# Attention with a top-32 mask and two gated MLPs on one core: the mask by a steep ramp on ScalarE, and half of the weight splits inside the first MLP unit

## What was changed

- The mask: instead of a compare and multiply on VectorE after the exponential, ScalarE computes `Prelu(scale * score - scale * kth)` with a slope of 1e30 below zero, and then the exponential of that with the bias `scale * kth - scale * max`; the sum comes from the exponential's accumulator. The two biases are made by GpSimd after the last top-k pass.
- The weight chunks of the first MLP: seven of the sixteen are split ahead of it, the other nine are split straight into the ring while the first unit uses them.
- For the even ones of the first 16 tiles the lo part of the transposed tile is made on VectorE from PSUM.
- DMA issues for the raw weights and the kept splits move from SyncE's queue to ScalarE's, the w1 and w2 splits go by half rows, and every position of the orders is set anew.

```diff
+STEEP = 1.0e30
...
+AHEAD_CHUNKS = 7
+UNIT0 = [7, 8, 9, 0, 10, 1, 11, 2, 12, 3, 13, 4, 14, 5, 15, 6]
...
+def is_direct(n):
+    return n < FC1 and UNIT0[n] >= AHEAD_CHUNKS
+
+
+def chunk_fill(i):
+
+    return i if i < AHEAD_CHUNKS else AHEAD_CHUNKS + UNIT0.index(i)
...
+def on_vector(t):
+
+    return t < 16 and t % 2 == 0
...
-M0 = 9.372
+M0 = 9.886
...
-TOP_SPAN = 0.879
+TOP_SPAN = 0.802

 LAG = {
...
 }
...
+def chunk_at(i, part):
+
+    if i < AHEAD_CHUNKS + 3:
+        return LAG["WS"] + LAG["WS_PACE"] * (i + 0.5 * part)
+    return MLP_AT["HY"[part], 0, chunk_fill(i) - AHEAD_CHUNKS - 3] + LAG["WS_LATE"]
...
@@ sync
...
             def load_win(n):
-                u, f = divmod(n, FC1)
-                place = (FC1 + n) % 3
-                if n < 3:
-                    sp.wait_ge(win_kept[place], 16 * kept_by(FC1 + n - 3))
-                else:
-                    sp.wait_ge(h_ready, n - 2)
-                if u == 0:
-                    sp.wait_ge(win_kept[f % 3], 16 * kept_by(f))
+                place = (AHEAD_CHUNKS + n) % 3
+                w_place_free(sp, AHEAD_CHUNKS + n, 0)
+                w_kept(sp, n, win_kept)
+                c = UNIT0[n] if n < FC1 else n % FC1
                 sp.dma_start(win[:, place].rearrange("p a n -> p (a n)").bitcast(F32),
-                             win_split[f]).then_inc(win_loaded[place], 16)
+                             win_split[c]).then_inc(win_loaded[place], 16)
...
@@ gpsimd
...
+                elif kind == "BOUNDS":
+                    s = op[1]
+                    pool.wait_ge(topk_step, 14 * s + 14)
+                    if s >= 2:
+                        pool.wait_ge(masked, 2 * s - 2)
+                    nc.gpsimd.tensor_scalar(bounds[:, s % 2], top[:, s % 2, :, 0:TOPK:TOPK - 1], -SCALE, None,
+                                            ALU.mult).then_inc(bounds_ready, 1)
+                    pool.wait_ge(bounds_ready, s + 1)
+                    if s >= 2:
+                        pool.wait_ge(probs_ready, 2 * s - 2)
+                    nc.gpsimd.tensor_tensor(shift[:, s % 2, :], bounds[:, s % 2, :, 0], bounds[:, s % 2, :, 1],
+                                            ALU.subtract).then_inc(bias_ready, 1)
+                    before = (bias_ready, s + 1)
...
-                elif kind == "LO":
+                elif kind == "LO" and not on_vector(op[1]):
                     t = op[1]
                     cols = slice(P * (t % 2), P * (t % 2) + P)
                     pool.wait_ge(p_rounded, t + 1)
                     nc.gpsimd.tensor_tensor(pT[:, KCH:2 * KCH, cols], p_raw[:, t % 2, :, :],
-                                            pT[:, 0:KCH, cols].bitcast(F32), ALU.subtract).then_inc(p_split, 1)
-                    before = (p_split, t + 1)
+                                            pT[:, 0:KCH, cols].bitcast(F32), ALU.subtract).then_inc(p_split[t % 2], 1)
+                    before = (p_split[t % 2], t // 2 + 1)
...
@@ scalar
...
+                elif kind == "WSK":
+                    i = op[1]
+                    place = chunk_fill(i) % 3
+                    act.wait_ge(w_ready[0], i + 1)
+                    nc.scalar.dma_start(win_split[i], win[:, place].rearrange("p a n -> p (a n)").bitcast(F32)).then_inc(win_kept[place], 16)
+                    act.wait_ge(w_ready[1], i + 1)
+                    nc.scalar.dma_start(wout_split[i], wout[:, place].rearrange("p a n -> p (a n)").bitcast(F32)).then_inc(wout_kept[place], 16)
+                    if i + 2 < FC1:
+                        load_raw(i + 2)
...
+                elif kind == "MASK":
+
+                    t = op[1]
+                    s, lane = divmod(t, 2)
+                    act.wait_ge(bias_ready, s + 1)
+                    if t >= 4:
+                        act.wait_ge(transposed, t - 3)
+                    nc.scalar.activation(probs[:, t % 4, :], scores[:, t % 4, :], ACT.Prelu,
+                                         bias=bounds[:, s % 2, lane, 1:2], scale=SCALE, alpha=STEEP).then_inc(masked, 1)
                 elif kind == "EXP":
                     t = op[1]
                     s, lane = divmod(t, 2)
-                    act.wait_ge(max_ready, s + 1)
-                    if t >= 4:
-                        act.wait_ge(transposed, t - 3)
-                    nc.scalar.activation(probs[:, t % 4, :], scores[:, t % 4, :], ACT.Exp,
-                                         bias=neg_max[:, s % 2, lane:lane + 1], scale=SCALE).then_inc(exp_ready, 1)
+                    act.wait_ge(masked, t + 1)
+                    if s >= 2:
+                        act.wait_ge(den_ready, s - 1)
+                    nc.scalar.activation(probs[:, t % 4, :], probs[:, t % 4, :], ACT.Exp, bias=shift[:, s % 2, lane:lane + 1],
+                                         accum_out=den[:, s % 2, lane:lane + 1]).then_inc(probs_ready, 1)
                 elif kind == "EV":
                     t = op[1]
-                    s = t // 2
+                    s, lane = divmod(t, 2)
                     act.wait_ge(transposed, t + 1)
-                    if t >= 2:
-                        act.wait_ge(p_split, t - 1)
                     if s:
+                        act.wait_ge(p_split[lane], s)
                         act.wait_ge(pv_ready, s)
-                    cols = slice(P * (t % 2), P * (t % 2) + P)
-                    nc.scalar.copy(p_raw[:, t % 2, 0:KCH - 1], ps_t[:, :, :])
-
-
-                    nc.scalar.copy(p_raw[0:D, t % 2, KCH - 1].bitcast(F32R), ps_tail)
-                    nc.scalar.copy(p_raw[D:P, t % 2, KCH - 1], ps_tail)
+                    cols = slice(P * lane, P * lane + P)
+
+                    if on_vector(t):
+                        nc.scalar.copy(pT[0:D, 2 * KCH - 1, cols], ps_tail)
+                    else:
+                        nc.scalar.copy(p_raw[:, lane, 0:KCH - 1], ps_t[:, :, :])
+                        nc.scalar.copy(p_raw[0:D, lane, KCH - 1], ps_tail)
+                        nc.scalar.copy(p_raw[D:P, lane, KCH - 1], ps_tail)
...
@@ vector
...
-                elif kind == "NEG":
-                    s = op[1]
-                    dve.wait_ge(topk_step, 14 * s + 2)
-                    if s >= 2:
-                        dve.wait_ge(exp_ready, 2 * s - 2)
-                    nc.vector.tensor_scalar(neg_max[:, s % 2, :], top[:, :, 0], -SCALE, None, ALU.mult).then_inc(max_ready, 1)
-                elif kind == "KEEP":
-                    t = op[1]
-                    s, lane = divmod(t, 2)
-                    dve.wait_ge(topk_step, 14 * s + 12 + lane + 1)
-                    dve.wait_ge(exp_ready, t + 1)
-                    nc.vector.scalar_tensor_tensor(probs[:, t % 4, :], scores[:, t % 4, :], top[:, lane, TOPK - 1:TOPK],
-                                                   probs[:, t % 4, :], ALU.is_ge, ALU.mult,
-                                                   accum_out=den[:, s % 2, lane:lane + 1]).then_inc(probs_ready, 1)
...
+                elif kind == "LO":
+                    t = op[1]
+                    cols = slice(P * (t % 2), P * (t % 2) + P)
+                    dve.wait_ge(p_rounded, t + 1)
+                    nc.vector.tensor_tensor(pT[:, KCH:2 * KCH - 1, cols], ps_t[:, :, :], pT[:, 0:KCH - 1, cols].bitcast(F32),
+                                            ALU.subtract)
+                    nc.vector.tensor_tensor(pT[D:P, 2 * KCH - 1, cols], ps_tail, pT[D:P, KCH - 1, cols].bitcast(F32),
+                                            ALU.subtract).then_inc(p_split[t % 2], 1)
...
@@ tensor
...
+                        if on_vector(t - 1):
+                            pe.wait_ge(p_split[(t - 1) % 2], (t - 1) // 2 + 1)
...
+                    place = (AHEAD_CHUNKS + n) % 3
+                    if is_direct(n):
+                        pe.wait_ge(w_ready[0], UNIT0[n] + 1)
+                    else:
+                        pe.wait_ge(win_loaded[place], 16 * load_count(n))
```

More of the change, by code:

```diff
@@ L37, with kept_count, load_count @@
 NG, NR = 4, 5
+AHEAD_CHUNKS = 7
[4 more added lines that the diff above has]
+    return i if i < AHEAD_CHUNKS else AHEAD_CHUNKS + UNIT0.index(i)
+def kept_count(i):
+    return sum(1 for j in range(i + 1) if (chunk_fill(j) - chunk_fill(i)) % 3 == 0)
+def load_count(n):
+    return sum(1 for m in range(n % 3, n + 1, 3) if not is_direct(m))
+def on_vector(t):
+    return t < 16 and t % 2 == 0
 W34_PARTS = 4
@@ L143, in pe_order @@
         for part in range(W34_PARTS):
-            out.append((0.6 + 0.75 * m + 0.19 * part, ("W34", m, part)))
+            out.append((LAG["W34"] + LAG["W34_PACE"] * (m + part / W34_PARTS), ("W34", m, part)))
     return sorted(out, key=lambda o: o[0])
+def chunk_at(i, part):
+    if i < AHEAD_CHUNKS + 3:
+        return LAG["WS"] + LAG["WS_PACE"] * (i + 0.5 * part)
+    return MLP_AT["HY"[part], 0, chunk_fill(i) - AHEAD_CHUNKS - 3] + LAG["WS_LATE"]
 def weight_steps():
[L149 to L153, removed]
```

(109 more changed lines are left out.)

141 lines of the change are left out of this document (44 added, 97 removed), and 14 rows, old and new, of the table LAG.

## What the kernel has to compute

```python
scores = scale * np.matmul(q, k.transpose(0, 1, 3, 2))      # q, k, v: 4 x 8 x 576 x 64
kth = np.partition(scores, -32, axis=-1)[..., -32:-31]
scores = np.where(scores >= kth, scores, -1e9)
attn = np.exp(scores - scores.max(-1, keepdims=True))
attn = attn / (attn.sum(-1, keepdims=True) + 1e-9)
x = np.matmul(attn, v)                                       # laid out as 2304 x 512
h = x @ w_in                                                 # 512 x 2048
x2 = (h * (1 / (1 + np.exp(-h)))) @ w_out                    # 2048 x 512
out = ((x2 @ w1) * (x2 @ w2) @ w3) @ w_out2                  # 512 x 1024 twice, 1024 x 1024, 1024 x 512
```

## Where the time went without the edit

| what | us |
|---|---|
| median of 3 runs | 1191.87 (1189.11 to 1192.12) |
| profiled execution, its own time | 1189.89 |
| profiled execution, span | 1188.1 |
| TensorE busy (PE) | 1083.1 (91%) |
| VectorE busy (DVE) | 1020.4 (86%) |
| GpSimd busy (POOL) | 737.0 (62%) |
| ScalarE busy (ACT) | 713.8 (60%) |

### Profiler output for the unedited kernel

The page is one execution under the profiler, slowest core; times in us unless marked ns, Lnnn a source line. Parts: engine busy times, 40 slices in busy tenths (PEclk is TensorE's granted clock), DMA queues, the critical chain, the costliest instruction groups (busy, mean ns, idle before and its releaser), DMA issues.

```text
span 1188.1 us, 24154 instructions
## 1 busy us (share of the span) xinstructions
PE 1083.1 (91%) x7968; PEld 1001.6 (84%) x7968; DVE 1020.4 (86%) x2258; ACT 713.8 (60%) x1769; POOL 737.0 (62%) x723
## 2 busy tenths in 40 slices
PE   3788468999999999999899999999999999999998
PEld 2344358898998999989899999898999999999997
DVE  4689899999988999999989999999999999995110
ACT  3467566666765676666666666666666666664321
POOL 4689677767775566677765656777555655654211
PEclk9889779999999999999999999999999999999999
DMA  9999858877996499679965996799559946963862
GB/s 270 369 400 345 312 156 310 312 208 219 358 344 240 152 328 322 206 225 371 367 204 180 330 323 205 235 366 365 177 180 334 328 137 237 329 234 114 332 241 101
DMA packets 130491, 319.84 MB, mean 269 GB/s; under 512 B 14400, under 2 KB 44096, under 8 KB 130368
## 3 DMA queue, kind: packets, MB, share of 16 engines
q1 hardware_dynamic: 130368, 318.30, 78.3%
HBM read 272.63 MB, written 45.61 MB: 268 GB/s over the span
## 4 chain that ended last, share of the span: by engine, by line
PE 33%; DVE 33%; issue 11%; DMA 10%; SPq 6%; POOL 4%; ACT 4%; ACTq 0%; POOLq 0%; DVEq 0%
DVE rest L729 12%; DVE top L727 9%; DMA wout<-wout_split 6%; DVE probs L742 5%; PE ps_h L916 4%; PE ps_h L918 4%; PE ps_h L917 4%; PE ps_x L855 3%; PE ps_s L829 2%; PE ps_t L842 2%; DMA win<-win_split 2%; DVE gate L771 2%; PE ps_y L929 2%; PE ps_y L931 2%; PE ps_y L930 2%
## 5 line engine op out<-in xcount | busy, mean ns | idle before, releaser
L727 DVE MAX8 top<-rest 128x8 f32<-128x576 f32 x432 | 308.7, 750 | 0.0
L577 POOL TENSOR_TENSOR g_lo<-gate,g_hi 128x256 fp32r<-128x256 f32 x216 | 172.8, 800 | 205.7 <-ACT g_hi L694 204.8
L565 POOL TENSOR_TENSOR pT<-p_raw,pT 128x640 fp32r<-128x640 f32 x144 | 227.1, 1580 | 40.9 <-ACT pT L654 40.8
L729 DVE MATCH_REPLACE8 rest<-top,rest 128x576 f32<-128x576 f32 x288 | 212.5, 746 | 0.0
L558 POOL TENSOR_SCALAR probs<-probs,rden 128x576 f32<-128x576 f32 x144 | 107.7, 749 | 137.0 <-DVE rden L756 136.4
L900 PE MATMUL ps_y<-g_hi,wout 128*128 128x256 f32 x576 | 167.9, 292 | 10.9 <-DMA wout<-wout_split 10.5
L916 PE MATMUL ps_h<-x_hi,w_hi 128*128 128x256 f32 x576 | 166.0, 288 | 3.7 <-DVE x_lo L784 3.7
L881 PE MATMUL ps_h<-x_hi,win 128*128 128x256 f32 x576 | 166.7, 289 | 2.9 <-DVE gate L771 1.5
L742 DVE SCALAR_TENSOR_TENSOR probs<-scores,top,probs 128x576 f32<-128x576 f32 x144 | 160.8, 1144 | 8.1 <-ACT probs L637 8.1
L694 ACT CAST g_hi<-gate 128x256 fp32r<-128x256 f32 x216 | 88.5, 410 | 126.9 <-DVE gate L771 83.0
L902 PE MATMUL ps_y<-g_hi,wout 128*128 128x256 f32 x576 | 163.6, 284 | 0.0
(11 more groups left out here) (69 smaller groups left out, 2885.7 us busy)
## 6 DMA issues: line engine op xcount, KB each, us to landing
win<-win_split SPq DMA_DIRECT2D x144, 512.0 KB, 6.2
wout<-wout_split SPq DMA_DIRECT2D x144, 512.0 KB, 5.9
wout<-w_dram SPq DMA_DIRECT2D x72, 512.0 KB, 4.3
v_split<-v_dram SPq DMA_DIRECT2D x64, 320.0 KB, 5.2
k_split<-k_dram SPq DMA_DIRECT2D x64, 288.0 KB, 6.0
v_dram<-v_split SPq DMA_DIRECT2D x32, 320.0 KB, 6.5
k_raw<-kT SPq DMA_DIRECT2D x64, 144.0 KB, 6.1
k_dram<-k_split SPq DMA_DIRECT2D x32, 288.0 KB, 7.8
```

The lines of the kernel that those rows point to most:

```text
L565: nc.gpsimd.tensor_tensor(pT[:, KCH:2 * KCH, cols], p_raw[:, t % 2, :, :], pT[:, 0:KCH, cols].bitcast(F32), ALU.subtract).then_inc(p_split, 1)
L577: nc.gpsimd.tensor_tensor(g_lo[:, n % NR, :], gate[:, n % NG, :], g_hi[:, n % NR, :].bitcast(F32), ALU.subtract).then_inc(g_split, 1)
L727: nc.vector.max(best[:, 8 * n:8 * n + 8], sc if step == 0 else left).then_inc(topk_step, 1)
L729: nc.vector.match_replace(left, best[:, 8 * n:8 * n + 8], sc if step == 1 else left, BELOW_ALL).then_inc(topk_step, 1)
```

## Timing with the edit

Change in run time: -2.7%.

The changed kernel takes 1159.26 us in the median of four runs (1158.48 to 1159.88), the kernel before 1191.8 us. The ratio is 0.9731, with a 95% interval from 0.9715 to 0.9748: 32.5 us less. The profiled execution took 1159.88 us, its span is 1158.1 us.

The account below looks back on a forecast made before the run. From 166 us TensorE bounds, VectorE second; before that VectorE, GpSimd and DMA share the stage. 1192 less 24 ahead of the MLP less 15 of TensorE's idle time gives 1153 us, range 1132 to 1180.

Parts of the forecast that it names:

- VectorE as the second bound, and its fall to some 850 us: From 166 us on, VectorE (858 of 894 us) is second bound; losing 144 multiplies of 1.14 us brings it to some 850.
- ScalarE with one more pass of 0.79 us, off the limit: One more 576-column pass per lane on ScalarE, 114 us in all on an engine busy 714 of 1188 us, not limiting.
- The stage ahead of the MLP, 24 us off: Before the MLP, VectorE loses 10 steps of 2.3 us, GpSimd 24 us, DMA nine chunks; the stage shortens by 24 us.
- The idle time of TensorE behind the start, 15 us off: Behind the stage ahead of the MLP, 15 of TensorE's 37 us idle go, as VectorE's slack partly covers the normalisation wait.
- TensorE's busy time behind the start, taken as unchanged: Behind the stage ahead of the MLP, TensorE's work stays as it was; no time taken off for it.
- The way to the other side, 1215 us by the longer chain: Longer mask chain and ScalarE's queue idle TensorE 1 us in each of 62 later steps: 1215 us; chance of slower 0.09.

## Review

### Why the prediction came out as it did

The main cause of the measured 32.5 us is VectorE's time, in an order that has room for the longer chain of the mask. In the kernel before, VectorE was busy 380 and 386 of 400 us (240 to 640 and 640 to 1040 us), while attention and MLP run together. The masked multiply and the negated maximum went to ScalarE and GpSimd, and VectorE's busy time fell from 1020 to 869 us. With three maximum passes that nobody uses put into each step of the changed kernel, 163 us of VectorE and nothing else, the time went back to 1192.0 us, the time of before (ratio 1.0004). Between the first result of the first MLP and the last unit TensorE's idle time rose from 15.4 to 40.4 us with its products and its busy time unchanged, so that this stretch took 903.0 us; it takes 878.0 us in the changed kernel and 908.6 in the kernel before. So the load brings back 25.0 of the 30.6 us that were gained there. That the whole time comes out the same is in part chance, as another 6.9 us were lost ahead of that stretch, where the change had gained nothing.

It is a gain that needs a second part: room in the order. The mask moved alone, in the old order, took 1271 us: VectorE waited 3.8 us in the mean step at the sum for ScalarE's second exponential, with the next top-k behind it. From the last top-k pass to the normalised tile it is 3.9 us in a step of the kernel before and 10.1 in one of the changed kernel, where the sum and the transposes stand later. The new order with the mask on VectorE took 1221 us, and 1236 us with earlier places for the exponential, the multiply and the sum. Of the kernels run, only the one with both took 1159 us.

Point by point:

- The forecast of 1153 us in all: 1159.3 us measured, within the range of 1132 to 1180 us.
- VectorE as the second bound, and its fall to some 850 us: held in kind, 869 us measured. The forecast took off the durations of the multiply, 165 us, and the busy time fell by 151. The negated maximum (30.9 us) went as well, which the forecast did not count. The lo part of eight tiles came in (0.69 and 0.28 us each), and the addition behind the sum takes 0.42 us a step and not 0.24. The rest of the difference is overlap: neighbouring instructions overlap in the records, so durations add up to more than busy time.
- ScalarE with one more pass of 0.79 us, off the limit: held, 0.78 us, ScalarE busy 812 of 1158 us. The Trainium skill, "ScalarE: Activation LUTs" (section "What ACT_TABLE_LOAD costs"), has an activation with a bias from memory at about 280 ns plus 0.833 ns for each element of a partition, an estimate of 760 ns for 576 columns; the trace agrees, with 778 and 771.
- The stage ahead of the MLP, 24 us off: this step failed. The stage was 10.7 us shorter, and the first MLP of the first unit took 11.2 us longer, so nothing was left at its result (240.4 us before, 240.9 after). The forecast took nine chunks of splits on GpSimd, 24 us, out of this stage. The trace has only six of the sixteen chunks split behind the start of the MLP, 12 operations of 1.29 us, so 15.5 us. And these were moved to where TensorE works, not removed: with all sixteen ahead the MLP started 18.8 us later, its run over the first unit took 15.2 us less, and the whole kernel took 1164.2 us, 4.9 more. VectorE's 23 us did not leave this stage either: it is busy 126.4 us in it before and 123.1 after.
- The idle time of TensorE behind the start, 15 us off: this held in size and in kind. It fell by 16.3 us, from 31.7 to 15.4, and the waits of the transposes, 15.8 us before, are gone.
- TensorE's busy time behind the start, taken as unchanged: the second step that failed, a term put at nothing that measured 14.3 us. Thirteen fewer products in this stretch, at 0.128 us each, are 1.7 us of it; the cause of the rest stays open. VectorE's load does not set it, since the kernel with the three added passes has the same 862.6 us. Nor does the new order or the moved mask alone: the new order with the mask on VectorE has 870.5 and 885.7 us in the same stretch, the old order with the mask moved 892.2, the kernel before 876.9.
- That 1153 us is so near is in part luck: 24 us too much ahead of the first MLP's result and 16 too little behind it nearly cancel.
- The way to the other side, 1215 us by the longer chain: its mechanism is real in the old order, where the time rose by 79 us over the kernel before. In the changed kernel VectorE's wait at the sum is 17.9 us in all, against 273.6 with the mask moved in the old order. The transposes and the sum have later places there, 1.47 and 1.42 of a step and not 1.21 and 1.04, which the forecast did not weigh; no run moved these places alone, so that they are the reason is argued.

Left open: why the new order with the mask on VectorE is 29 to 44 us slower than the kernel before, at the same load of VectorE or near it (1016 and 1051 us, before 1020). The place differs. The run with late places reaches the first MLP's result at 267.9 us and not at 240.4, which is 27.5 of the 33.7 us by which the profiled spans differ. The run with early places reaches it at 251.2 us and then takes 946.0 us to the last unit and not 908.6. An order made for the mask on VectorE, with the other changes kept, was not run. Nor was it separated what GpSimd's shorter subtractions give (0.06 to 0.24 us each, `g_lo` and the splits of queries and keys).

### What to carry to other kernels

In this kernel a second engine that was 95 to 97% busy cost TensorE time, although no single wait for a normalised tile was longer than 1.0 us between the first MLP's result and the last unit. To price the relief of such an engine, load it again with instructions that nobody uses and see how much of the gain goes away; compare it stretch by stretch, as two equal totals can hide different losses. When an operation moves to a less busy engine and the chain grows, look at its consumers in every in-order queue, a tiny one such as the sum too: here an instruction of two columns, once a step, held VectorE for 273.6 us in all. Work taken out of the start and put into the first full stage is moved, not saved: 10.7 us less and then 11.2 more.

### What the runs showed of the hardware

The multiply with two tile operands on VectorE and GpSimd's operations lengthen each other. The masked multiply of 128x576 took from 0.80 to 2.6 us in the kernel before, 1.14 in the mean. With it gone, some of GpSimd's own subtractions are shorter with the same shape: the `g_lo` of 128x256 fell from 800 to 742 ns, the `q_lo` from 1013 to 802, the 64x576 one of the keys from 1657 to 1422. Which are hit depends on what runs beside the multiply: the subtraction for the transposed tile stayed (1580 and 1573 ns), and with the multiply put back in the new order at late places the keys' took 1704 ns and `q_lo` 801. From the kernel before and from the changed one:

```profile
L522 POOL TENSOR_TENSOR q_lo<-q_raw,q_hi 128x256 fp32r<-128x256 f32 (+1 forms) x72 | 72.9, 1013 | 12.4 <-ACT q_hi L591 12.4
```

```profile
L552 POOL TENSOR_TENSOR q_lo<-q_raw,q_hi 128x256 fp32r<-128x256 f32 (+1 forms) x72 | 57.7, 802 | 0.7 <-ACT q_hi L644 0.6
```

A multiply added right behind the last pass raised GpSimd's `bounds` of 4 columns from 223 to 877 ns, while added maximum passes, which read one tile, left it at 223. The Trainium skill, "SBUF — State Buffer" (section "SBUF: two separate sides"), describes a pair of ports that the two engines share by an exclusive lock for a whole instruction, taken on VectorE's side among others by operations with two inputs in SBUF. These runs agree: 223 ns beside the passes with one input, 877 beside the multiply with two.

The sum that ScalarE's exponential delivers is a second instruction of 183 to 213 ns, 191 in the median, behind each of the 144 passes, 27.7 us in all, which the forecast did not have. It partly overlaps its neighbours in the records: ScalarE's busy time rose by 98 us, less than the ramp's own 112. And the ramp, the exponential and the hyperbolic tangent alternated through the whole kernel with a single table load of 1.28 us at the start.
